# Layer 2's logits in an array of their own, the overflow of layer 2 ahead of its experts, and resized fillers between two expert layers

## The edit

The added logits get an array `l_dram` of their own, set to zero at the start; rows of `x_dram` shrink to 520 numbers. GpSimd scatters an expert's logits (32 bytes a row) ahead of its rows, from buffers `yl` of their own; behind the last expert, VectorE makes the logits before the row sums. SyncE waits for the logits' scatters alone, and reads them back in one transfer. GpSimd waits for the row scatters before layer 2's gathers. All engines that run layer 2's overflow do so ahead of its experts instead of at the end; the overflow's buffers move. The fillers ahead of `place(L2)` go from 24 to 32, those in it from 12 to 4.

```diff
-    WCOL = D + E
-    XW = D + 2 * E
+    WCOL = D
+    XW = D + E
...
+    l_dram = nc.dram_tensor("l_dram", (N, E), F32).ap()
...
-    ov_w1, ov_w2 = at("ov_w1", R0, [P, KC, F]), at("ov_w2", R0 + W, [P, FC, D])
+    ov_w1, ov_w2 = at("ov_w1", 6 * W, [P, KC, F]), at("ov_w2", 7 * W, [P, FC, D])
...
             for w in range(2):
-                sp.wait_ge(y_out[w], 16 * (L2.results // 2))
+                sp.wait_ge(yl_out[w], 16 * (L2.results // 2))
             overflow.run(L1, overflow_weights)
-            for a in range(NT // J):
-                sp.dma_start(lgd[:, a * J:(a + 1) * J, :], token_rows(x_dram)[:, a, :, D:WCOL]).then_inc(lgd_in, 16)
+            sp.dma_start(lgd[:].rearrange("p (a j) e -> p a (j e)", j=J),
+                         l_dram.rearrange("(a p j) e -> p a (j e)", p=P, j=J)).then_inc(lgd_in, 16)
             store_weights(2)
+            overflow.run(L2, overflow_weights)
             second_weights(L2)
...
             for w in range(2):
                 sp.wait_ge(y_out[w], 16 * (LAST // 2))
-            overflow.run(L2, overflow_weights)
...
+            pool.dma_start(l_dram.rearrange("(a p j) e -> p a (j e)", p=P, j=J),
+                           ex[:].rearrange("p (a j) e -> p a (j e)", j=J)).then_inc(spare_out, 16)
...
+            def scatter_logits(e):
+                pool.wait_ge(yl_sb, L1.nt * (e + 1))
+                for t, (s, n) in enumerate(L1.tiles[e]):
+                    r = e * L1.nt + t
+                    G.indirect_dma_start(
+                        out=l_dram, out_offset=bass.IndirectOffsetOnAxis(ap=L1.rows_of[0:n, r:r + 1], axis=0),
+                        in_=yl[r % 2][0:n, :], in_offset=None,
+                        bounds_check=N - 1, oob_is_err=False).then_inc(yl_out[r % 2], 16)
...
+                else:
+                    for w in range(2):
+                        pool.wait_ge(y_out[w], 16 * (L2.results // 2))
...
                 if L is L2:
-                    pool.wait_ge(known, 2)
+                    overflow.run(L2, overflow_rows)
...
+                    if L is L1:
+                        scatter_logits(e)
                     scatter(L, e)
...
             def result_logits(e):
                 rows = L1.rows[e % len(L1.rows)]
+                dve.wait_ge(back_done, L1.nt * (e + 1))
...
-                    V.tensor_scalar(yrow[r % 2][0:n, D:WCOL], sums8[t][0:n, :], rows[0:n, t, WCOL:WCOL + 1], None,
-                                    ALU.mult).then_inc(y_sb, 1)
+                    if r >= 2:
+                        dve.wait_ge(yl_out[r % 2], 16 * (r // 2))
+                    V.tensor_scalar(yl[r % 2][0:n, :], sums8[t][0:n, :], rows[0:n, t, WCOL:WCOL + 1], None,
+                                    ALU.mult).then_inc(yl_sb, 1)
...
+            result_logits(E - 1)
             result(E - 1)
-            result_logits(E - 1)
-            for w in range(2):
-                dve.wait_ge(y_out[w], 16 * (L2.results // 2))
             overflow.run(L1, overflow_math)
...
             know(L2)
+            overflow.run(L2, overflow_math)
...
-                keep_warm(Y[0], 12)
+                keep_warm(Y[0], 12 if L is L1 else 4)
...
-            keep_warm(TR[0], 24)
+            keep_warm(TR[0], 32)
             place(L2)
+            overflow.run(L2, overflow_products)
...
-            overflow.run(L2, overflow_products)
```

More of the change, by code:

```diff
@@ L69, in build @@
     x_dram = nc.dram_tensor("x_dram", (N + 1, XW), F32).ap()
+    l_dram = nc.dram_tensor("l_dram", (N, E), F32).ap()
     L1.source, L2.source = x_dram, x_dram
     L1.target, L2.target = x_dram, out
-    L1.width, L2.width = D + E, D
     def up32(n):
@@ L109, in build @@
     assert 3 * L1.nt * XW * 4 <= 2 * ROWS
-    yrow = [at(f"yrow{u}", YROW + u * XW * 4, [P, XW]) for u in range(2)]
+    yrow = [at(f"yrow{u}", YROW + u * D * 4, [P, D]) for u in range(2)]
     hs = [at(f"hs{u}", HS + u * L1.n * 4, [P, L1.n]) for u in range(2)]
@@ L140, in build @@
     assert XA + NT * XW * 4 <= R0 and ATT + 2 * NT * NH * 4 <= PS and 4 * KV >= 2 * W and 4 * KV + NT * NH * GH * 4 <= 3 * W
-    ov_w1, ov_w2 = at("ov_w1", R0, [P, KC, F]), at("ov_w2", R0 + W, [P, FC, D])
-    ov_xt = at("ov_xt", R0 + 2 * W, [P, KC, BLOCK])
-    ov_rows = at("ov_rows", R1, [OP, OT, XW])
-    ov_yt = at("ov_yt", R1 + OT * XW * 4, [P, KC, OP])
+    ov_w1, ov_w2 = at("ov_w1", 6 * W, [P, KC, F]), at("ov_w2", 7 * W, [P, FC, D])
+    ov_xt = at("ov_xt", R0, [P, KC, BLOCK])
+    ov_ht = at("ov_ht", R0 + KC * BLOCK * 4, [P, FC, BLOCK])
+    ov_rows = at("ov_rows", R0 + (KC + FC) * BLOCK * 4, [OP, OT, XW])
+    ov_yt = at("ov_yt", R0 + (KC + FC) * BLOCK * 4 + OT * XW * 4, [P, KC, OP])
     ov_scaled = at("ov_scaled", HS, [OP, D])
-    ov_ht = at("ov_ht", R1 + ROWS, [P, FC, BLOCK])
     zero = at("zero", HS, [P, D])
-    assert 2 * W + KC * BLOCK * 4 <= R1 - R0 and FC * BLOCK * 4 <= ROWS and D * 4 <= SM - HS
-    assert OT * XW * 4 + KC * OP * 4 <= ROWS
+    assert (KC + FC) * BLOCK * 4 + OT * XW * 4 + KC * OP * 4 <= R1 - R0 and D * 4 <= SM - HS
     hot = at("hot", SM, [P, NT, P], F32R)
@@ L180, in build @@
     mx, mn = const("mx", [NT]), const("mn", [NT])
-    lgb, lgd = const("lgb", [NT, E]), lg[:, :, 0:E]
+    lgb, lgd = const("lgb", [NT, E]), const("lgd", [NT, E])
+    yl = [const(f"yl{u}", [E]) for u in range(2)]
     sh, ex = const("sh", [NT, E]), const("ex", [NT, E])
@@ L249, in build @@
         y_done, y_sb, y_out = sem("y_done"), sem("y_sb"), two("y_out")
+        yl_sb, yl_out, ov_lout = sem("yl_sb"), two("yl_out"), sem("ov_lout")
         lgb_sb, lgd_in = sem("lgb_sb"), sem("lgd_in")
@@ L406, in _ @@
             G.memset(xa[:, NT - 1, 0:D], 0.0)
+            G.memset(ex[:], 0.0)
             G.iota(lane[:], [[1, P]], base=0, channel_multiplier=0, allow_small_or_imprecise_dtypes=True)
@@ L456, in overflow_rows @@
                 G.sem_inc(held, 1)
+                if L is L1:
+                    for t in range(OT):
+                        G.indirect_dma_start(
+                            out=l_dram, out_offset=bass.IndirectOffsetOnAxis(ap=ov_rows_of[:, t:t + 1], axis=0),
+                            in_=yl[t][0:OP, :], in_offset=None,
+                            bounds_check=N - 1, oob_is_err=False).then_inc(ov_lout, 16)
+                    pool.wait_ge(ov_lout, (n + 1) * (16 * OT))
+                    G.sem_inc(held, 1)
                 for t in range(OT):
@@ L459, in overflow_rows @@
                         out=L.target, out_offset=bass.IndirectOffsetOnAxis(ap=ov_rows_of[:, t:t + 1], axis=0),
-                        in_=yrow[t][0:OP, 0:L.width], in_offset=None,
+                        in_=yrow[t][0:OP, 0:D], in_offset=None,
                         bounds_check=N - 1, oob_is_err=False).then_inc(ov_out, 16)
@@ L474, in scatter @@
                     r = L.results + col
-                    pool.wait_ge(y_sb, r + 1)
+                    pool.wait_ge(y_sb, L1.nt * (e + 1) if L is L1 else r + 1)
                     G.indirect_dma_start(
                         out=L.target, out_offset=bass.IndirectOffsetOnAxis(ap=L.rows_of[0:n, col:col + 1], axis=0),
-                        in_=yrow[r % 2][0:n, 0:L.width], in_offset=None,
+                        in_=yrow[r % 2][0:n, 0:D], in_offset=None,
                         bounds_check=N - 1, oob_is_err=False).then_inc(y_out[r % 2], 16)
@@ L484, in _ @@
                     pool.wait_ge(x_out, 16 * NCH)
-                    pool.wait_ge(spare_out, 16)
+                    pool.wait_ge(spare_out, 32)
+                else:
+                    for w in range(2):
+                        pool.wait_ge(y_out[w], 16 * (L2.results // 2))
                 pool.wait_ge(w_out, 16 * (NT // J) * (1 if L is L1 else 2))
@@ L512, in _ @@
                         gather(L, e + len(L.rows))
-                overflow.run(L, overflow_rows)
+                if L is L1:
+                    overflow.run(L1, overflow_rows)
+            for w in range(2):
+                pool.wait_ge(y_out[w], 16 * (LAST // 2))
         @block.scalar
@@ L640, in exps @@
                 act.wait_ge(shifted, n)
+                if n == 1:
+                    act.wait_ge(spare_out, 32)
                 A.activation(ex[:], sh[:], ACT.Exp).then_inc(exped, 1)
@@ L734, in norm @@
                     dve.wait_ge(ov_out, 16 * OT)
-                    dve.wait_ge(spare_out, 16)
+                    dve.wait_ge(spare_out, 32)
                 V.tensor_tensor(xa[:, t, 0:D].rearrange("p (m a d) -> p m a d", m=PAIRS, a=2),
@@ L876, in overflow_math @@
                     V.tensor_scalar(ov_ht[:, f, :], HID[f % 2][:, 0:BLOCK], 0.0, None, ALU.max).then_inc(ov_h, 1)
+                for w in range(2):
+                    dve.wait_ge(y_out[w], 16 * (L2.results // 2))
                 for t in range(OT):
@@ L889, in overflow_math @@
                     dve.wait_ge(ov_yl, n * OT + t + 1)
-                    V.tensor_copy(yrow[t][0:OP, D:WCOL], ov_yl_ps[t]).then_inc(ov_ysb, 1)
```

(20 more changed lines are left out.)

## The program it belongs to

```python
def _moe_ref(x, w_skip, w_gate, w1, w2):
    do_compute = x @ w_skip > 0
    out = x.copy()
    xc = x[do_compute]
    logits = xc @ w_gate
    e_idx = np.argmax(logits, axis=1)
    ...                      # gate_w: softmax probability of the chosen expert
    for e in range(E):
        mask = e_idx == e
        h = np.maximum(xc[mask] @ w1[e], 0.0)
        y[mask] = gate_w[mask, None] * (h @ w2[e])
    out[do_compute] = xc + y
    return out

def _moe2_ref(x, w_gate, w1, w2, capacity):
    logits = x @ w_gate
    ...                      # argmax, gate_w; each expert keeps its first `capacity` rows
    h = np.maximum(np.einsum('ecd,edf->ecf', disp, w1), 0.0)
    y = np.einsum('ecf,efd->ecd', h, w2)
    ...                      # out[i] = gate_w[i] * y of the row's place, or 0
```

## Baseline

| what | value |
|---|---|
| median of 3 runs | 579.34 us (576.54 to 579.76) |
| profiled execution, its own time | 579.63 us |
| its span | 577.9 us |
| TensorE busy (PE) | 544.4 us, 94% of the span |
| VectorE, ScalarE, GpSimd busy | 320.3, 276.2, 163.9 us |
| granted TensorE clock, mean | 0.97 |
| layer 1's last product ends / layer 2's first expert product begins | 272.86 / 307.73 us |

### Profiler output for the unedited kernel

One profiled execution on the slowest core, in us unless ns is written; L12 is line 12 of the kernel. 1 busy time (PEld: TensorE's weight loads), 2 busy tenths in 40 slices (PEclk: granted clock), 3 DMA queues, 4 the chain that ended last, 5 costly groups with the idle time before them and its releaser, 6 DMA issues.

```text
span 577.9 us, 10238 instructions
## 1 busy us (share of the span) xinstructions
PE 544.4 (94%) x4000; PEld 486.4 (84%) x4001; DVE 320.3 (55%) x661; ACT 276.2 (48%) x597; POOL 163.9 (28%) x163
## 2 busy tenths in 40 slices
PE   7689999999999999997689999999999999999993
PEld 7678779899999999997679889898987979797881
DVE  0114999868868877886345635355353627355410
ACT  1018962667757766863004635255353536354420
POOL 6002662353363264324130020130402113130101
PEclk9798998999999999999888999999999999999998
DMA  8995332797567576720129752735645361420000
GB/s 278 396 410 198 154 130 77 241 398 283 209 231 252 201 277 218 252 81 21 25 59 338 293 201 64 251 121 167 221 146 186 121 251 50 168 55 19 14 19 13
DMA packets 46805, 102.43 MB, mean 177 GB/s; under 512 B 11531, under 2 KB 11531, under 8 KB 46752
## 3 DMA queue, kind: packets, MB, share of 16 engines
q1 hardware_dynamic: 39328, 86.23, 41.6%
q0 software_dynamic: 5536, 15.41, 8.3%
q10 hardware_dynamic: 1888, 0.07, 0.2%
HBM read 89.70 MB, written 13.51 MB: 179 GB/s over the span
## 4 chain that ended last, share of the span: by engine, by line
PE 82%; DVE 8%; DMA 4%; issue 2%; ACT 1%; SPq 1%; POOL 0%; POOLq 0%; DVEq 0%
PE bank L1189 8%; PE bank L1157 8%; PE bank L1191 8%; PE bank L1190 8%; PE bank L1139 8%; PE bank L1144 7%; PE bank L1143 7%; PE bank L1145 7%; PE bank L1120 4%; PE bank L1159 3%; PE bank L1141 3%; PE bank L1174 3%; PE bank L1024 3%; DMA vin<-in_v 3%; PE bank L1067 2%
## 5 line engine op out<-in xcount | busy, mean ns | idle before, releaser
L909 DVE TENSOR_TENSOR w2l<-w2raw,w2h 128x512 fp32r<-128x512 f32 x128 | 88.4, 690 | 64.4 <-ACT w2h L609 61.8
L476 POOL DMA_INDIRECT out_rows<-yrow,rows_of x24 | 25.5, 1063 | 212.5 <-ACT yrow L672 198.4
L1143 PE MATMUL bank<-xt,w1h 128*128 128x352 f32 (+6 forms) x256 | 79.5, 311 | 0.0
L1144 PE MATMUL bank<-xt,w1h 128*128 128x352 f32 (+6 forms) x256 | 79.5, 311 | 0.0
L1145 PE MATMUL bank<-xt,w1l 128*128 128x352 f32 (+6 forms) x256 | 79.3, 310 | 0.0
L609 ACT CAST w2h<-w2raw 128x512 fp32r<-128x512 f32 x128 | 78.4, 613 | 0.0
L1189 PE MATMUL bank<-w2h,ht 128*128 128x512 f32 (+6 forms) x192 | 77.1, 401 | 0.0
L1190 PE MATMUL bank<-w2l,ht 128*128 128x512 f32 (+6 forms) x192 | 75.7, 394 | 0.0
L1191 PE MATMUL bank<-w2h,ht 128*128 128x512 f32 (+6 forms) x192 | 75.6, 394 | 0.0
L1157 PE MATMUL bank<-ht,w2h 128*128 128x384 f32 (+5 forms) x256 | 69.3, 353 | 0.6 <-DVE yt L930 0.6
L1139 PE MATMUL bank<-xt,w1h 128*128 128x384 f32 (+5 forms) x256 | 68.6, 351 | 0.3 <-DVE xt L961 0.3
(11 more groups left out here) (140 smaller groups left out, 987.3 us busy)
## 6 DMA issues: line engine op xcount, KB each, us to landing
w1raw<-in_moe_w SPq DMA_DIRECT2D x16, 2048.0 KB, 9.4
w2raw<-in_moe_w SPq DMA_DIRECT2D x16, 2048.0 KB, 9.3
x_dram<-xa SPq DMA_DIRECT2D x6, 792.0 KB, 3.3
qin<-in_q SPq DMA_DIRECT2D x4, 1152.0 KB, 14.6
kin<-in_k SPq DMA_DIRECT2D x3, 1152.0 KB, 17.7
vin<-in_v SPq DMA_DIRECT2D x3, 1152.0 KB, 18.6
kin<-in_k SPq DMA_DIRECT2D x2, 576.0 KB, 5.6
vin<-in_v SPq DMA_DIRECT2D x2, 576.0 KB, 6.8
```

The source lines that it names most:

```text
L909: V.tensor_tensor(w2l[:, f, :], w2raw[g % 2][:, f, :], w2h[:, f, :].bitcast(F32), ALU.subtract)\
L1143: T.matmul(ps, w1h[:, c, cols], xth[:, c, 0:n], start=(c == 0), stop=False)
L1144: T.matmul(ps, w1h[:, c, cols], xtl[:, c, 0:n], start=False, stop=False)
```

## Timing with the edit

The edit cost 2.0% of the run time.

The changed kernel took 590.41 us (median of 6 runs, 587.94 to 592.55); the kernel before took 578.41 us in 6 runs of its own (576.54 to 581.04). The ratio is 1.0205, with a 95% interval of 1.0167 to 1.0243: slower by 2%, where faster by 0.9% was forecast.

The account below looks back on a forecast made before the run. TensorE's expert products were taken to bound the kernel outside the hand-over and the end. Hand-over savings 5.0, less 1.0 for slow fillers, plus 1.3 at the end gave 5.3 us: 579.3 to 574.0 us, range 571.0 to 577.0.

Parts of the forecast that it names:

- The step that failed: Layer 1: TensorE's expert products stay untouched; two extra small scatters per expert fall on GpSimd, busy 28%, at no charge.
- The hand-over: From layer 1 to layer 2, where TensorE has no expert to work on: 5.0 us saved, 1.0 us charged.
- The savings: Hand-over chain: logits before last row sum 0.75 us, smaller second scatter 0.8, single read back 1.5; scan 3.0 us earlier.
- 5.0 was the sum: Hand-over, up to the table: 5.0 us saved, including about 2.5 us in the placing with four fillers instead of twelve.
- the 1.0 us that had been charged for fillers at a low clock: Hand-over, before layer 2's experts: fillers plus overflow check need 7.6 us, rows 7.7, a near tie; 1.0 us charged.
- The overflow test: TensorE's check moved before layer 2: 2.4 us, as after layer 1, behind 5.2 us of fillers, together 7.6 us.
- The end: After the last scatter's instruction, 7 us before the span's end: removing four engines' checks should give 1.3 us.
- The strongest way to a slower time: Hand-over: low clock through 32 and 22 fillers, offsets 3.5 us late, first transposes 4.7; about 583.7 us; slower 0.04.

## Looking back

### Why the prediction was wrong

The forecast was 574.0 us, from 571.0 to 577.0; the measured time was 590.4 us.

**The main cause is the order of GpSimd's transfers in layer 1.** The two logits scatters stand ahead of the row scatters and of the gather for the expert three ahead, and move them back by about 3 us (the last gather came 7.56 us behind the first scatter in one expert, instead of 4.31); the rows then arrive after TensorE wants them. Layer 1's last product ended 11.4 us later (284.24 instead of 272.86 us). With the gather moved ahead of all scatters, and every transfer kept, it ended at 270.80 us and the kernel took 578.5 us instead of 590.4. The reverse holds as well: 3 us of memsets on GpSimd ahead of the row scatters in the kernel before, and no transfer added, made layer 1's last product end at 284.51 us, and the time 590.4 us beside 580.7 us of the kernel before in the same round.

**The step that failed** was half a sentence: the extra scatters "fall on GpSimd, busy 28% of the span", and the change was said to leave layer 1's products alone, so the scatters were priced at nothing. A busy share says how much work an engine has, not how late its next instruction may be. The slack was in the trace before: in one expert, the last gather was issued at 191.71 us and such gathers took 6.8 us to land (median), so the rows came near 198.5 us, and TensorE's transposes of them began at 199.12 us. That is 0.6 us; in the next expert it was about nothing (212.34 + 6.8 = 219.1, against 219.17 us). In the changed kernel two instructions, of 1.37 and 1.72 us in that expert, were put in front of that.

**How 3 us became 11.4 us.** The delay comes with every expert, and no wait is made up: GpSimd's first scatters of the experts 0 to 6 came 0.3, 0.5, 2.2, 5.7, 9.3, 11.4 and 11.5 us later than in the kernel before. TensorE's recorded waits for rows make 5.5 us of this, in four experts. Behind the first three of them the granted clock fell to 0.50, the lower of its two levels, 1.2 GHz. The clock was 0.97, 0.95, 0.91 and 0.91 in stretches of 21, 21, 20 and 20 us, where it had been 1.00; from this, an estimate of the time lost is 0.6 + 1.1 + 1.8 + 1.8 = 5.3 us, about as much again as the waits.

**The row scatters are part of it.** In the kernel before they were issued ahead of the 2 MB load of the next w1, and landed in 2.4 us (median); in the changed kernel they came behind its issue, and took 6.6 us, with the gathers on the same queue behind them. With the 3 us of memsets put into the kernel before between the scatters and the gather, so that the scatters still came first, the gather was issued as late as in the changed kernel, but landed in 4.5 us, and the kernel took 584.3 us: about half of the loss. The Trainium skill ("DMA: Bandwidth & Descriptors", section "Issuing engines are not separate DMA queues") says that transfers of SyncE and GpSimd end up on the same 16 DMA engines and interleave there. The traces agree with the sharing: gathers issued ahead of the load landed in 3.5 us (with the gather moved first), and those issued while it ran, right behind scatters, in 6.3 us (in the changed kernel). How much of that is the load's and how much that of the scatters ahead on the queue was not separated further.

**What was right.** The hand-over was forecast 4.0 us shorter, net, and became 3.7 us shorter. That it came so close is in part luck, as two errors cancel. The savings were smaller: the logits arrived 2.2 us earlier behind the last product, not 3.0 (283.75 - 272.86 = 10.9 us before, 292.96 - 284.24 = 8.7 us after), because the scatter of 32 bytes a row took 2.76 us to land where 2.0 had been put, against 2.80 us for whole rows. The table of row numbers came 3.8 us earlier, where 5.0 was the sum. But the 1.0 us that had been charged for fillers at a low clock did not have to be paid: the 22 fillers behind the table did slow down, from 5.2 to 7.5 us, but ended at 310.5 us, and the rows landed at 311.2 us. The overflow test, put at 2.4 us behind these fillers, took at most the 0.7 us between, as TensorE's wait there ended with the rows.

**The end** was forecast 1.3 us shorter, because four engines no longer test for overflow there; it became 2.7 us longer, so the term had the wrong sign. In the profile before, most of these tests were not what ended the span: TensorE, VectorE and SyncE reached their closing DRAIN by 572.8 us, and the span ended at 577.9 us, with that of GpSimd, which began at 570.5 us and took 7.2 us. In the changed kernel GpSimd waits for the last scatters first, began its DRAIN 1.6 us later, counted from the last evacuation, and took 8.2 us. Taking the wait away shortened the end by 1.2 us in a profile; the medians of ten runs each, 577.9 and 578.5 us, do not settle it. What sets the length of GpSimd's DRAIN stays open.

**The strongest way to a slower time** that had been named, a low clock through the fillers, cost nothing: the fillers ahead of the placing ran at 0.63 for 3.7 us and then at 0.94, and ended just as the scan was ready; those behind the table slowed down, but ended before the rows. The clock that cost time fell in layer 1.

Without its harm in layer 1 the change is worth little: with the gather moved first, 578.5 us, at a ratio of 0.9985 (0.9964 to 1.0006), no difference that can be told from none. The profile of that run was 1.8 us shorter than that of the kernel before: 2.1 us in layer 1 and 2.4 us in the hand-over (where the changed kernel's profile had 3.7), with 2.7 us given back at the end.

### What to carry to other kernels

Before adding an instruction to an idle engine, look at what that engine issues next, and at the slack of that: the landing of its transfer against the start of its first reader. A queue that issues both prefetches and stores should issue the prefetch as soon as its buffer is free, ahead of stores that nobody waits for yet; here that took the kernel from 590.4 to 578.5 us. Look also at what a delay moves behind the start of a large load: here the same 3 us of memsets cost about twice as much when they stood ahead of the row scatters (590.4 us) and not behind them (584.3 us); the kernel before took 580.7 and 579.5 us in these rounds.

### What was not expected of the hardware

- A scatter of 32 bytes a row took as long as one of 2 KB a row: 2.76 and 2.80 us to land behind layer 1's last expert, and GpSimd was busy 1.27 us (mean of 16) with each in layer 1, no less than with a scatter of rows in the kernel before (1.16 us).
- The same gathers took 2.7 to 7.5 us to land, by where the 2 MB weight load and the scatters stood.
- 5.5 us of waits cost TensorE about 5 us more in clock, by the estimate above. The clock fell to 0.50 behind a wait of 0.73 us, and stayed at 1.00 behind one of 0.96 us.
- GpSimd's closing DRAIN took 7.2 us in the kernel before, 8.2 us in the changed kernel, and 9.3 us without the wait for the last scatters, and ended the span each time.
